# Output tiles that are attention blocks, places and gates kept on chip, a moved square, and 16-bit one-hot sources

### What does this kernel compute?

```python
# attention, per batch b of 4 and head h of 8, 576 tokens, head size 64
scores = q @ k.T / sqrt(64) + decay            # causal, decay = cum[i] - cum[j]
attn   = softmax(scores)
x      = attn @ v                              # rows: 2304 tokens x 512
# mixture of 8 experts, one expert a token
logits = normalized(x) @ normalized(expert_emb).T / tau
expert_idx = argmax(logits);  gate_w = softmax(logits)[expert_idx]
h = max(x[mask] @ w1[e], 0);  out[mask] = gate_w * (h @ w2[e])
# output stage
h = max(x @ w1, x @ w2, x @ w3)                # 512 -> 768
y = h @ w_out                                  # 768 -> 512
```

### Which lines change?

1. An output tile is no longer 128 consecutive tokens. The first 16 output tiles are the 16 whole attention blocks, the last 2 hold two tails of 64 rows each. With that, places and gates are laid out by three copies of DVE each; the tails of odd batches move from partitions 0 to 63 up to partitions 64 to 127 by one small transfer on chip, for places and for gates. The stores to `pos_dram` and `gate_dram` and the loads back are gone. The output rows are stored by tile, the last two tiles in two pieces of 64 rows, in an unrolled loop.
2. In attention, the square comes before the copy of the second block instead of behind it.
3. The tables `row_no`, `all_tiles`, `token_no` and the tiles `tile_of`, `row_of`, `tile_hot` that the one-hot matrices are made from are bfloat16 instead of float32; one more conversion of 20 columns is made for it.

```diff
@@ -68,8 +68,6 @@
     d.cum_dram = nc.dram_tensor("cum_dram", [d.NH, 2, d.S], F32).ap()
     d.x_dram = nc.dram_tensor("x_dram", [d.N, d.DM], F32).ap()
     d.ys_dram = nc.dram_tensor("ys_dram", [d.NT * P, d.DM], F32).ap()
-    d.pos_dram = nc.dram_tensor("pos_dram", [d.N], I32).ap()
-    d.gate_dram = nc.dram_tensor("gate_dram", [d.N], F32).ap()
 
     with ExitStack() as top:
         def keep(name, shape, dt=F32):
@@ -87,7 +85,7 @@
         d.raw_loaded = [sem(f"raw_loaded{q}") for q in range(d.QW)]
         d.pieces_high, d.pieces_split = sem("pieces_high"), sem("pieces_split")
         d.onehot_ready, d.now_ready = sem("onehot_ready"), sem("now_ready")
-        d.x_stored, d.pos_stored, d.rows_loaded = sem("x_stored"), sem("pos_stored"), sem("rows_loaded")
+        d.x_stored, d.tails_moved, d.rows_loaded = sem("x_stored"), sem("tails_moved"), sem("rows_loaded")
 
         d.token_at = keep("token_at", [P, d.NT], U32)
         d.rows = keep("rows", [P, d.DM])
@@ -95,8 +93,8 @@
 
         d.pos = keep("token_pos", [P, d.N // P], U32)
         d.gate = keep("token_gate", [P, d.N // P])
-        d.pos_blocks = keep("pos_blocks", [P, d.NC], U32)
-        d.gate_blocks = keep("gate_blocks", [P, d.NC])
+        d.odd_pos = keep("odd_tails_pos", [TAIL, d.NH // d.HB // 2], U32)
+        d.odd_gate = keep("odd_tails_gate", [TAIL, d.NH // d.HB // 2])
 
         d.wa_h = keep("wa_high", [P, d.KA, d.FC], F32R)
         d.wa_l = keep("wa_low", [P, d.KA, d.FC], F32R)
@@ -125,9 +123,9 @@
                 d.ones = shared("ones", [P, P], BF16)
                 d.before = shared("before", [P, P], BF16)
                 d.tile_no = shared("tile_no", [1, d.NT, d.E])
-                d.row_no = shared("row_no", [P, P])
-                d.all_tiles = shared("all_tiles", [P, d.NT])
-                d.token_no = shared("token_no", [P, d.NC, 2])
+                d.row_no = shared("row_no", [P, P], BF16)
+                d.all_tiles = shared("all_tiles", [P, d.NT], BF16)
+                d.token_no = shared("token_no", [P, d.NC, 2], BF16)
                 d.weight = shared("weight", [P, d.E])
                 d.ssq = shared("ssq", [P, d.NC])
                 with ExitStack() as ctx:
@@ -592,10 +590,10 @@
                             exponentials(k, p, u + 1)
                         elif not last:
                             exponentials(k + 1, 1 - p, 0)
+                        if u == 1 and squares is not None:
+                            square_of(squares)
                         if u in by_act:
                             copy(k, p, u)
-                        if u == 1 and squares is not None:
-                            square_of(squares)
                         if u == 2 and prepare:
                             split_q(k + 2, p, count + 1)
 
@@ -794,13 +792,12 @@
     return d.wexp_h[:, s, j, at], d.wexp_l[:, s, j, at]
 
 
-def token_runs(d, flat, blocks):
-
-    by_batch = flat.rearrange("(b t) -> b t", t=d.S)
-    blocks = blocks[:, :].rearrange("p (b n) -> p b n", n=d.NB)
-    whole = P * (d.NB - 1)
-    return [(by_batch[:, whole:d.S].rearrange("b p -> p b"), blocks[0:TAIL, :, d.NB - 1])] + [
-        (by_batch[:, i * P:(i + 1) * P].rearrange("b p -> p b"), blocks[:, :, i]) for i in range(d.NB - 1)]
+def by_output_tile(d, blocks, tiles, odd):
+
+    of = blocks.rearrange("p (b n) -> p b n", n=d.NB)
+    whole = d.NH // d.HB * (d.NB - 1)
+    return [(tiles[:, 0:whole].rearrange("p (b n) -> p b n", n=d.NB - 1), of[:, :, 0:d.NB - 1]),
+            (tiles[0:TAIL, whole:], of[0:TAIL, 0::2, d.NB - 1]), (odd[:, :], of[0:TAIL, 1::2, d.NB - 1])]
 
 
 def routing(nc, d, sem):
@@ -834,16 +831,17 @@
         tiles = sb("tiles", [P, E])
         base = sb("base", [P, E])
         pos = sb("pos", [P, NC])
-        pos_u, gate = d.pos_blocks, d.gate_blocks
+        gate = sb("gate", [P, NC])
         passed = sb("passed", [1, NT, E])
         expert_f = sb("expert_f", [1, NT])
         tile_i = sb("tile_i", [P, NC], I32)
         tile_of = sb("tile_of", [P, NC])
-        row_of = sb("row_of", [P, NC])
+        tile_of_b = sb("tile_of_b", [P, NC], BF16)
+        row_of = sb("row_of", [P, NC], BF16)
 
 
         row_hot = sb("row_hot", [P, NC, P], BF16)
-        tile_hot = sb("tile_hot", [P, NC, NT])
+        tile_hot = sb("tile_hot", [P, NC, NT], BF16)
         tile_token = sb("tile_token", [P, NC, 2, NT], BF16)
         token_parts = sb("token_parts", [P, 2, NT])
         psC = ps("r_psC", [P, 512])
@@ -866,13 +864,12 @@
                 for q in range(2):
                     sp.wait_ge(d.pieces_split, q + 1)
                     load_expert(sp, d, 0, 1, q)
-                sp.wait_ge(pos_ready, 1)
-                with nc.allow_non_contiguous_dma(reason="one word a token"):
-                    for to, of in token_runs(d, d.pos_dram, pos_u):
-                        sp.dma_start(to, of.bitcast(I32)).then_inc(d.pos_stored, 16)
-                    sp.wait_ge(gate_ready, 1)
-                    for to, of in token_runs(d, d.gate_dram, gate):
-                        sp.dma_start(to, of).then_inc(d.pos_stored, 16)
+                whole = d.N // P - d.NH // d.HB // 2
+                with nc.allow_non_contiguous_dma(reason="two words a row"):
+                    sp.wait_ge(pos_ready, 3)
+                    sp.dma_start(d.pos[TAIL:P, whole:], d.odd_pos[:, :]).then_inc(d.tails_moved, 16)
+                    sp.wait_ge(gate_ready, 4)
+                    sp.dma_start(d.gate[TAIL:P, whole:], d.odd_gate[:, :]).then_inc(d.tails_moved, 16)
 
             @block.gpsimd
             def _(pool):
@@ -929,16 +926,15 @@
                     "p (n e) -> p n e", e=E)), place[:, :, :], ALU.add))
                 link(nc.vector.tensor_tensor(rank[:, :, :], by_expert(place[:, :, :]), onehot[:, :, :], ALU.mult))
                 link(nc.vector.tensor_reduce(pos[:, :], rank[:, :, :], AX.X, ALU.add))
-                nc.vector.tensor_copy(pos_u[:, :], pos[:, :]).then_inc(pos_ready, 1)
-
                 link(nc.vector.tensor_copy(tile_i[:, :], pos[:, :]))
                 link(nc.vector.tensor_single_scalar(tile_i[:, :], tile_i[:, :], P.bit_length() - 1,
                                                     ALU.logical_shift_right))
+                nc.vector.tensor_copy(tile_of_b[:, :], tile_i[:, :]).then_inc(split_ready, 1)
                 nc.vector.tensor_copy(tile_of[:, :], tile_i[:, :]).then_inc(split_ready, 1)
-                dve.wait_ge(split_ready, 1)
+                dve.wait_ge(split_ready, 2)
                 link(nc.vector.scalar_tensor_tensor(out=row_of[:, :], in0=tile_of[:, :], scalar=-float(P),
                                                     in1=pos[:, :], op0=ALU.mult, op1=ALU.add))
-                nc.vector.tensor_tensor(tile_hot[:, :, :], row(tile_of[:, :], NT), col(all_tiles[:, :], NC), ALU.is_equal
+                nc.vector.tensor_tensor(tile_hot[:, :, :], row(tile_of_b[:, :], NT), col(all_tiles[:, :], NC), ALU.is_equal
                                         ).then_inc(tile_hot_ready, 1)
 
                 for i in range(NC // QC):
@@ -958,6 +954,9 @@
                 link(nc.vector.tensor_scalar(expert_f[:, :], expert_f[:, :], float(E - 1), None, ALU.min))
                 nc.vector.tensor_copy(d.tile_expert[:, :], expert_f[:, :]).then_inc(tables_ready, 1)
 
+                for to, of in by_output_tile(d, pos[:, :], d.pos, d.odd_pos):
+                    nc.vector.tensor_copy(to, of).then_inc(pos_ready, 1)
+
                 dve.wait_ge(norm_done, 1)
                 link(nc.vector.tensor_scalar(norm[:, :], norm[:, :], 1e-6, None, ALU.add))
                 link(nc.vector.reciprocal(norm[:, :], norm[:, :]))
@@ -967,6 +966,9 @@
                 link(nc.vector.tensor_reduce(gate[:, :], expo[:, :, :], AX.X, ALU.add))
                 link(nc.vector.tensor_scalar(gate[:, :], gate[:, :], 1e-9, None, ALU.add))
                 nc.vector.reciprocal(gate[:, :], gate[:, :]).then_inc(gate_ready, 1)
+                dve.wait_ge(gate_ready, 1)
+                for to, of in by_output_tile(d, gate[:, :], d.gate, d.odd_gate):
+                    nc.vector.tensor_copy(to, of).then_inc(gate_ready, 1)
 
                 for q in range(2, d.QW):
                     dve.wait_ge(d.pieces_high, q + 1)
@@ -1026,7 +1028,7 @@
     up_done, relu_done, hT_done = sem("up_done"), sem("relu_done"), sem("hT_done")
     h_hi, h_whole, h_lo = sem("m_h_hi"), sem("m_h_whole"), sem("m_h_lo")
     down_done, y_copied, y_stored = sem("down_done"), sem("y_copied"), sem("y_stored")
-    token_loaded, pool_passed = sem("token_loaded"), sem("m_pool_passed")
+    pool_passed = sem("m_pool_passed")
 
     wa_h, wa_l = (w[:, :, :].rearrange("p f n -> p (f n)") for w in (d.wa_h, d.wa_l))
     QA = d.KA * d.FC // d.PW
@@ -1068,11 +1070,6 @@
                 next_product(0, 1, range(2, d.QW))
                 for signal in d.from_one:
                     sp.sem_inc(signal, 1)
-                sp.wait_ge(d.pos_stored, 32 * d.NB)
```

(27 more changed lines are left out.)

### What did one profiled run look like?

One profiled execution on the slowest core, in us unless ns is written; L12 is line 12 of the kernel. 1 busy time (PEld: TensorE's weight loads), 2 busy tenths in 40 slices (PEclk: granted clock), 3 DMA queues, 4 the chain that ended last, 5 costly groups with the idle time before them and its releaser, 6 DMA issues. The chain is left out here.

```text
span 976.1 us, 17879 instructions
## 1 busy us (share of the span) xinstructions
PE 887.8 (91%) x5202; PEld 781.3 (80%) x5203; DVE 443.9 (45%) x921; ACT 373.4 (38%) x719; POOL 261.7 (27%) x260
## 2 busy tenths in 40 slices
PE   3999999999951699999999999949999999999997
PEld 3888888888840578888888888838999999999996
DVE  5676656666666386537588600003523131313121
ACT  4565656666670233334344444323421222221111
POOL 2222222222222345556565533322010100000000
PEclk9999989999975799999999999988999999999999
DMA  5344444545346866336366611014210200000000
GB/s 143 87 113 117 126 115 119 137 114 153 94 150 47 143 226 213 119 128 214 109 209 208 199 39 43 33 54 130 97 65 1 65 1 33 1 33 1 22 11 32
DMA packets 59343, 96.28 MB, mean 99 GB/s; under 512 B 33128, under 2 KB 33128, under 8 KB 59312
## 3 DMA queue, kind: packets, MB, share of 16 engines
q1 hardware_dynamic: 52272, 78.03, 29.3%
q0 software_dynamic: 3440, 11.27, 4.0%
q10 hardware_dynamic: 3600, 6.56, 1.7%
HBM read 79.69 MB, written 16.16 MB: 98 GB/s over the span
## 5 line engine op out<-in xcount | busy, mean ns | idle before, releaser
L698 PE MATMUL psO<-v_sb,pT 128*128 128x73 f32 (+2 forms) x960 | 124.2, 263 | 0.3
L698 PEld LDWEIGHTS psO<-v_sb,pT 128*128 128x128 f32 (+2 forms) x960 | 107.7, 175 | 13.2 <-issue 6.5
L1142 POOL TENSOR_TENSOR m_h_low<-hT,m_h_high 128x512 fp32r<-128x512 f32 x50 | 78.4, 1589 | 102.8 <-ACT hT L1190 102.8
L788 DVE TENSOR_TENSOR wexp_low<-raw,wexp_high 128x1024 fp32r<-128x1024 f32 x62 | 99.2, 1601 | 2.1
L1492 PE MATMUL o_psU<-x_high,wb_high 128*128 128x384 f32 x288 | 97.5, 339 | 0.0
L1494 PE MATMUL o_psU<-x_high,wb_low 128*128 128x384 f32 x288 | 96.3, 334 | 0.0
L1493 PE MATMUL o_psU<-x_low,wb_high 128*128 128x384 f32 x288 | 96.2, 334 | 0.0
L1094 DVE CAST wexp_high<-raw 128x1024 fp32r<-128x1024 f32 x60 | 57.3, 954 | 85.3 <-PE m_psY L1242 63.4
L568 ACT ACTIVATE prob<-negs,rowmin 128x128 f32<-128x128 f32 (+4 forms) x160 | 91.6, 593 | 9.1 <-DVE rowmin L450 8.3
L450 DVE CUSTOM_DVE_ANT_0 negs<-psS,later 128x128 f32<-128x128 f32 (+4 forms) x160 | 85.6, 540 | 9.4 <-PE psS L664 3.7
L663 PE MATMUL psS<-kh,qs 128*128 128x256 f32 (+2 forms) x192 | 75.9, 399 | 15.1 <-DMA kl<-cum_dram 15.1
(11 more groups left out here) (176 smaller groups left out, 1755.6 us busy)
## 6 DMA issues: line engine op xcount, KB each, us to landing
raw<-in_w SPq DMA_DIRECT2D x64, 512.0 KB, 4.9
qk_raw<-in_qk SPq DMA_DIRECT2D x64, 288.0 KB, 4.0
ys_dram<-y ACTq DMA_DIRECT2D x25, 256.0 KB, 2.0
vT_sb<-in_vT SPq DMA_DIRECT2D x16, 288.0 KB, 2.9
raw<-in_wf SPq DMA_DIRECT2D x6, 768.0 KB, 4.2
out_rows_dram<-out_rows SPq DMA_DIRECT2D x18, 256.0 KB, 2.0
v_sb<-in_v SPq DMA_DIRECT2D x32, 128.0 KB, 2.5
x_dram<-xall SPq DMA_DIRECT2D x16, 256.0 KB, 3.1
```

What stands on the lines that cost most here:

```text
L698: last = nc.tensor.matmul(psO[0:m, p, u * W:(u + 1) * W], pT[u][0:n, j * m:(j + 1) * m], v_sb[0:n, p, j, :], start=(j == 0), stop=(j == u))
L788: eng.tensor_tensor(low, d.raw[:, q, :], high.bitcast(F32), ALU.subtract).then_inc(d.pieces_split, 1)
L1142: nc.gpsimd.tensor_tensor(hl[:, half, :], hT[:, half, :], hh[:, half, :].bitcast(F32), ALU.subtract).then_inc(h_lo, 1)
```

### How long did it take before?

| what | value |
|---|---|
| device time, median of 3 | 984.05 us (983.45 to 985.04) |
| the profiled execution's own time | 978.22 us |
| its span | 976.1 us |
| busy PE / DVE / ACT / POOL | 91% / 45% / 38% / 27% |
| granted TensorE clock, mean | 0.963 |
| DMA packets, and those under 512 B | 59343, 33128 |

### What happened to the run time?

New time over old: 0.9696, so faster.

| | before | after | ratio, 95% interval |
|---|---|---|---|
| median on record | 983.75 us (4 runs) | 953.38 us (951.25 to 957.64, 4 runs) | 0.9696 (0.9657 to 0.9734) |
| the same two kernels later | 980.91 us (11 runs) | 955.78 us (951.19 to 964.87, 6 runs) | 0.9744 (0.9700 to 0.9789) |
| span of the profiled execution | 976.1 us | 953.2 us | |

The kernel became 30.4 us faster in the first comparison and 25.1 us in the second. The spans of the two profiled executions are 22.9 us apart. A ratio leaves out single runs that are more than 1.5% above the fastest of the same kernel; a median is over all runs.

What follows compares the result with a forecast made beforehand. PE was taken to set the pace nearly everywhere (91% busy). Savings of 11 + 4.4 + 7 + 1.5 = 24 us, less 2 us for a possibly delayed gather, gave 962 us, with a range of 957 to 970.

Steps and rivals of the forecast that it cites:

- the sum of 22 us: Whole kernel: savings of 11 + 4.4 + 7 + 1.5 = 24 us, with 2 us taken off.
- Attention: Attention: a square delays the next exponential, 0.49 us a head; moved into ACT's idle 2.02 us it is free, saving 11 us.
- Routing arithmetic: Routing: 16-bit sources shorten DVE's one-hot work, but POOL's products and added copies lie beside it; 0 for the chain.
- End of routing: Routing's end: the first gather lands late behind small packets; without them the stage ends near 311 us, saving 4.4 us.
- Second gather and slow clock: Experts: PE's 6.96 us wait for the second gather goes, 7 us; about 1.5 us of slow matmuls go too.
- Two microseconds taken off for weights that load earlier and delay a gather: Experts: weights now load earlier and may delay a gather, so 2 us come off the saving.
- Output: Output stage: the last tile needs two stores instead of one, costing below half a microsecond.
- The way to the other side: Square still delays PE, other transfers slow gathers; copies and tail store cost 2 to 3 us: 987 us; slower, chance 0.02.

### Why was the prediction right in direction and wrong in size?

The measured outcome: 983.75 us became 953.38 us, and in a second comparison 980.91 us became 955.78 us. The forecast was 962 us, with a range of 957 to 970 us. The mechanisms were right; two steps were not: 2 us were taken off for a delay that did not come, and the sum of 22 us, read from one profiled execution, was subtracted from a median that lay 5.8 us above that execution.

**Main cause.** Two idle times of PE went away, and they add. The larger is behind attention: places and gates had been stored to DRAM one word a token, in 4608 packets, and the gathers of the first two tiles of the experts (transfers that fetch the tile's rows by a list of tokens) stood among them. The first gather took 10.6 us instead of 3.5, the second was waited for by PE for 7 us. The tiles and places on chip alone, without the rest of the change, gave a ratio of 0.9849 (15 us). Putting only the stores back into the changed kernel, to memory that nothing reads, brought the two waits back, 6.5 us ahead of the first tile and 7.5 us ahead of the second, and the kernel took 970.8 us. Putting ten stores back with 1280 packets instead of 4608 brought back 2.9 us ahead of the first tile, and no time that the medians show (956.36 us against 955.78). The second idle time was in attention: with the square ahead of the copy, two heads take 15.48 us instead of 16.41, 10.6 us over the stage by the profiles; the square alone gave a ratio of 0.9898 (0.9839 to 0.9957). The two parts together make 0.975, the ratio of the second comparison (0.9744).

**Attention: 11 us forecast, 10.64 us in the profiles.** The forecast said that a square delays the next exponential by 0.49 us a head and fits into 2 us in which ACT is idle. The traces show both; the term was right.

**Routing arithmetic: 0 forecast, 0 measured.** The 16-bit sources of the one-hot matrices alone gave a ratio of 1.0003 (0.9985 to 1.0020), and from the last reciprocal to the list of tokens it is 21.79 us before, 21.76 us after.

**End of routing: 4.4 us forecast, 5.45 us in the profiles.** The reason given, a first gather that lands late behind small packets, is what the trace of the kernel before shows: the gather landed at 315.1 us, 5 us after SP's last issue (310.0) and 6 us after DVE's last split (309.1), and the stage ended at 315.6. The forecast put the new end at 311 us; the same point of the stage, 281.81 + 28.35, is 310.2 us. With the stores put back into the changed kernel, not all of the cost is packets: of the 6.5 us, 2.9 stay with few packets, because there SP's issues end late (299.1 us, 2.1 us after DVE). The kernel before had no such issue behind its stores.

**Second gather and slow clock: 7 + 1.5 us forecast, 8.2 us in the profiles** (7.34 to the second tile's transposes and 0.84 to the third's). Right.

**Two microseconds taken off for weights that load earlier and delay a gather: this is a step that failed.** The weights do load earlier (the next loads are issued 7.8 us after the first tile begins, against 17.9 us before), but in the changed kernel PE waits for no gather from 297 us to the end of the stage. The new waits there are 1.0 us for POOL's low part of the second tile and 0.3 us for a copy of ACT. Instead, 1.5 us more were saved later in the experts (tile 2 to output, 314.42 against 312.94 us), which the forecast had not counted; that they come from the loads of places and gates was not tried alone.

**Output: below 0.5 us forecast for the second store of the last tile, 0.7 us measured.** From the last copy of ACT to the end of the span it is 3.2 us in three profiles with the old tiles and 3.9 to 4.0 us in five with the new ones. The whole stage took 318.6 to 320.1 us and 320.1 to 320.8 us.

**The base of the subtraction, the larger failure.** The forecast took durations from a profiled execution of 978.22 us and subtracted their sum, 22 us, from a median of 984.05 us, as if the runs outside the profile lost nothing but what this profile showed. By the profiles the sum was right to 1 us (24 before the deduction, 22.9 measured); that is in part luck, as 1.5 us saved later in the experts and 1 us more at the end of routing stand against 2.2 us lost in the output stage and 0.7 ahead of the first reciprocal. By the medians the change saved 30.4 us in the first comparison and 25.1 us in the second. In the first, the median of before lies 5.5 us above its profiled execution and that of the changed kernel 1.6 us below (953.38 against 954.94 us). A saving of 25.1 us from 984.05 would have been 959 us, inside the range; the first comparison's 30.4 us are not. Runs of one kernel differ by their stretches at the lower clock: the kernel before took 977.46 us at a mean granted clock of 0.966 and 983.78 us at 0.957 on one chip. Of the 30 later runs of the kernel before, only one is above the 984.05 us that was forecast from. Why the medians are 2 to 7 us further apart than the profiles stays open; that the runs of before have more low-clock time is argued from these clocks, and of the kernel before only the execution of 978.22 us has a trace.

The range was also too narrow: no term for the difference of 5.8 us between profile and median stood in it, though the table of before showed it.

**The way to the other side.** The forecast named 987 us, if the square delayed PE as much from its new place and the gathers' slowness came from other transfers, so that nothing is won. Neither happened: in the square's stretch two heads took 15.43 us with the square alone moved, and the first gather landed after 3.5 us without the word stores and after 11.1 us with them back.

### What carries over to other kernels?

Stores of one word each keep the DMA queues busy long after they are issued, and their price is paid by whoever shares the queues: look at what lands late during such a transfer, above all a gather that a stage's end waits for. Where data must pass through DRAM, put the words of a partition side by side first (here four words a packet instead of one took the stores from 14.2 to 1.9 us); where it can be laid out so that it needs no passage, it costs a few copies of 0.2 us. Small work on an engine with idle time belongs in front of the operation that waits anyway, not behind it. And when a profile's own time lies away from the median by as much as a term of the sum, put that distance into the range.

### What did the runs show of the hardware that was not expected?

**Packets of four bytes.** The five word-a-token stores of the gates, four of 2.0 KB in 512 packets each and one of 1.0 KB, land after 13 to 14 us (medians); five of 2.0 KB with 128 packets each land after 1.9 us. The packets fell to 28%, the time to 13%. The Trainium skill, "DMA: Bandwidth & Descriptors", "Why small descriptors are slow (HBM only)", names a fixed overhead for each packet and a fixed amount of metadata for each operation. The direction agrees with the landings; here the loss was larger than in proportion to the number. As the words in a packet changed with the number, the runs do not part the two.

**The stores outlast their issues.** The second gather of the kernel with the stores put back was issued 7 us after the last issue of the word stores (299.4 us), and PE still waited 7.35 us for it.

```profile
306.23 1.85 POOL L754 DMA_INDIRECT rows<-x_dram,token_now  x1 [0.81 <-POOL token_now L1151]
```

It landed after 15.2 us; with ten stores in fewer packets the gather at the same place took 7.2 us, beside loads of weights of the same size. The word stores land up to 17.3 us after their issue, so until 311 us or later: from 303 to 309 us the DMA queues are full and move 19 GB/s. In the kernel before, which also loads places and gates back in that stretch, the second gather took 15.1 us, so the stores are enough to explain it.

**Stretches of lower clock under a busy PE.** In attention the granted clock falls for some microseconds at places that differ from run to run, while PE is busy throughout. In the changed kernel (stretch; busy time of PE, PEld, DVE, ACT, POOL; granted clock; DMA share; GB/s):

```profile
118.00:137.00 19.00, 18.91 (x154) 16.52 (x153) 14.17 (x49) 12.99 (x28) 4.87 (x7) 1.00 0.55 138
...
225.00:244.00 19.00, 18.95 (x129) 17.09 (x129) 11.57 (x41) 10.14 (x22) 4.71 (x7) 0.82 0.45 121
```

PE was busy for 19 us in both, but issued 129 matmuls instead of 154. 0.82 is the mean of a stretch partly at the lower level, 1.2 GHz: from 233 to 236 us the granted clock was 0.50. One such fall costs 3.0 us: from the first to the last reciprocal of attention it is 235.5 us with no fall (the changed kernel with ten stores in few packets), and 238.5 us with one and 241.4 us with two (two profiled executions of the changed kernel). The kernel before had one, from 118 to 137 us. There two heads took 18.82 us instead of 16.41, so it cost 2.4 us. That a fall costs less where PE has idle time beside it fits these numbers, but one fall is all that stands for it. What sets the place and the number was not found; with the square moved alone the four runs spread over 21 us (961.27 to 982.67), with the tiles alone over 3 us (962.33 to 965.00). That a denser attention stage draws more of these falls is not borne out: the profiled executions with the square at its old place had one, one and two of them, and those with it moved three, one, two, none and none (one of the three is the stretch from 36 to 59 us, where the record of the granted clock reads 1.00 and the products are as long as at the lower level).
